# Gate products of w2 from block transposes, routing by batch, and identity products in TensorE's waits

### What does this kernel compute?

```python
def _attn_ref(x, w_r, w_i, b_r, b_i):            # x: 4 x 2496 x 256
    X = np.fft.rfft(x, axis=1)
    Yr = X.real @ w_r - X.imag @ w_i + b_r
    Yi = X.real @ w_i + X.imag @ w_r + b_i
    Yr, Yi = soft_threshold(Yr, 0.01), soft_threshold(Yi, 0.01)
    return np.fft.irfft(Yr + 1j * Yi, n=2496, axis=1)

def _moe_ref(x, modality_id, w_gate, modality_bias, w1, w2):   # 9984 rows, 8 experts
    logits = x @ w_gate + modality_bias[modality_id]
    e_idx = argmax(logits, axis=1); gate = softmax(logits)[e_idx]
    out[mask_e] = gate * (relu(x[mask_e] @ w1[e]) @ w2[e])     # w1: 256x1024, w2: 1024x256

def _moe2_ref(x, w_gate, w1, w2):
    # tokens go to experts in falling order of x @ w_gate, 1248 to each expert
    out[mask_e] = relu(x[mask_e] @ w1[e]) @ w2[e]
```

### What does the change do?

VectorE transposes w2 in blocks of 32 x 32, straight from one load buffer into one of four result buffers, and there are no more transposes of w2 on TensorE. The second gate's weights are loaded into a table with four sets of eight columns, zero where a set does not belong to the 32 rows, so that one expert takes 16 products with 32 columns in place of 32 products with 8. Five experts are done within the units of stage 2 and three behind them. Routing is done for each batch when its logits are there, and only the offsets are added at the end. Products of the identity matrix, whose results are not used, are issued on TensorE at six places.

```diff
+W2_UNIT = (30, 32, 34, 36, 38)
+W2_STEP = {29: 5, 31: 6, 34: 7}
+FILL_STAGE3 = 24
+FILL_COUNTS = 8
+FILL_LIST = 28
+FILL_TILE = 12
+FILL_KEYS = 24
+FILL_TOTAL = 2
+FILL_ROUND = 9
...
         def load_w2f(q, e):
-            if e >= 2:
-                q.wait_ge(s_wt, 2 * e - 2)
-            q.dma_start(w2f[:, e % 2, :, :], A["moe_w2"][e].rearrange("(k p) d -> p k d", p=P)
-                        ).then_inc(s_wf[e % 2], 16)
+            if e:
+                q.wait_ge(s_wt, e)
+            for i in range(4):
+                q.dma_start(w2f[32 * i:32 * i + 32, :].rearrange("r (k d) -> r k d", k=KF),
+                            A["moe_w2"][e].rearrange("(i k r) d -> i r k d", i=4, k=KF)[i]).then_inc(s_wf, 16)
...
-            sp.dma_start(wg2[:, :, :], A["moe2_w_gate"].rearrange("(k p) e -> p k e", p=P)).then_inc(s_gin, 16)
+            sp.wait_ge(s_gz, 1)
+            for i in range(4):
+                sp.dma_start(wg2r[32 * i:32 * i + 32, :, i * E:(i + 1) * E],
+                             A["moe2_w_gate"].rearrange("(j r) e -> r j e", r=32)).then_inc(s_gin, 16)
...
+            def fill(n, bank):
+                for _ in range(n):
+                    pe.matmul(ps[:, bank, 0:P], ident[:, :], ident[:, :], start=True, stop=True)
...
+            def w2_gate2(e):
+                if e == 0:
                     pe.wait_ge(s_zv, PAIRS // 2)
-                pe.wait_ge(s_wtc, n + 1)
-                for f in range(4):
-                    for k in range(KD):
-                        last = pe.matmul(ps[:, 3, (4 * n + f) * E:(4 * n + f + 1) * E],
-                                         w2d[:, k, f * P:(f + 1) * P], wg2[:, k, :],
-                                         start=(k == 0), stop=(k == KD - 1))
+                pe.wait_ge(s_wt, e + 1)
...
+                for h in range(2):
+                    for j in range(D // 32):
+                        last = pe.matmul(gate[:, h, :, :], blocks[:, j, h, :],
+                                         wg2r[:, j, :].rearrange("p (i c) -> p i c", i=4), start=(j == 0), stop=(j == D // 32 - 1))
                 last.then_inc(s_wg, 1)
...
                 for t in third_steps(u):
                     third_step(t)
+                if u - 1 in W2_UNIT[:-1]:
+                    w2_gate2(W2_UNIT.index(u - 1))
             idft64_unit(UN - 1)
-            for n, t in enumerate(third_steps(UN)):
+            for t in third_steps(UN):
+                if t == (BATCH - 1) * PB:
+                    pe.wait_ge(s_za, PAIRS // 2)
+                    w2_gate2(4)
+                    fill(FILL_STAGE3, 4)
                 third_step(t)
...
+            for e in range(len(W2_UNIT), E):
+                w2_gate2(e)
+            fill(FILL_COUNTS, 4)
+            pe.wait_ge(s_cnt, BATCH)
...
+            fill(FILL_LIST, 4)
             for g in range(LCH):
                 pe.wait_ge(s_o1, g + 1)
...
+            fill(FILL_TILE, 4)
             pe.wait_ge(s_route, 1)
...
+            fill(FILL_KEYS, 4)
             for r in range(ROUNDS):
                 select_count(0, r)
+                fill(FILL_TOTAL, 4)
                 select_total(0, r)
+                fill(FILL_ROUND, 4)
...
+            def w2_blocks(e):
+                v.wait_ge(s_wf, 64 * e + 64)
+                used = [n for n in range(e) if W2D_OF[n] == W2D_OF[e]]
+                if used:
+                    v.wait_ge(s_wg, used[-1] + 1)
+                v.transpose(w2d[W2D_OF[e]].rearrange("p (j k r) -> p j k r", k=KF, r=32),
+                            w2f.rearrange("p (k j c) -> p j k c", k=KF, c=32)).then_inc(s_wt, 1)
...
                 for t in third_steps(u):
                     third_copy(t)
+                    route_step(t)
+                if u in W2_UNIT:
+                    w2_blocks(W2_UNIT.index(u))
+            for t in third_steps(UN):
                 third_copy(t)
...
+                route_step(t)
+                if t in W2_STEP:
+                    w2_blocks(W2_STEP[t])
+            route_choice(BATCH - 1)
+            route_count(BATCH - 1)
+            route_gate(BATCH - 1)
```

More of the change, by code:

```diff
@@ L74 @@
 NEG = -1.6e38
+ROUTE_AT = [PB * (b + 1) + 1 for b in range(BATCH)]
 LOWEST = -1.5e38
-W2_HALVES = (1, 1, 1, 4, 1, 1, 1, 1, 1, 1, 1, 1, 1, 1, 0, 0, 0)
+W2_UNIT = (30, 32, 34, 36, 38)
[7 more added lines that the diff above has]
+FILL_ROUND = 9
 def tables():
@@ L178, in third_steps @@
     return range(at, at + steps[q])
-def w2_halves(n):
-    at = sum(W2_HALVES[:n])
-    return range(at, at + W2_HALVES[n])
 def sequence_order():
@@ L271, in build @@
         w1s = region_b[:, 0:E * KD * F].rearrange("p (e k f) -> p e k f", e=E, k=KD)
-        w2f = carve(region_a, E * KF * D + 2 * KD * D, 2 * KF * D).rearrange("p (u k d) -> p u k d", u=2, k=KF)
+        w2f = carve(region_a, E * KF * D + 2 * KD * D, KF * D)
+        w2d = [carve(region_a, at, KF * D) for at in (E * KF * D + 2 * KD * D + KF * D, 0, KF * D)]
+        w2d.append(carve(region_c, SLOTS * P, KF * D))
+        W2D_OF = (0, 0, 0, 0, 0, 1, 2, 3)
         assert E * KF * D + 2 * KD * D + 2 * KD * F <= RA
@@ L288, in build @@
         wg1 = sb("wg1", [P, KD, E])
-        wg2 = sb("wg2", [P, KD, E])
         dft64 = region_c[:, 0:SLOTS * P].rearrange("p (s c) -> p s c", c=P)
@@ L293, in build @@
         bias = region_c[:, 5120:5120 + D]
-        w2d = region_c[:, 0:KD * 512].rearrange("p (k f) -> p k f", k=KD)
         xtt = region_c[:, 5376:5376 + 2 * 4 * TP].rearrange("p (u q c) -> p u q c", u=2, q=4)
-        zeros = carve(region_b, b0, 870)
-        b0 += 870
+        zeros = carve(region_b, b0, ROW)
+        b0 += ROW
         mod = carve(region_b, b0, 2 * GC).bitcast(I32).rearrange("p (j w) -> p j w", w=2)
@@ L312, in build @@
         b0 += GC * E
+        ddb = carve(region_b, b0, JB * E).rearrange("p (j e) -> p j e", e=E)
+        b0 += JB * E
+        exb = carve(region_b, b0, JB * E).rearrange("p (j e) -> p j e", e=E)
+        b0 += JB * E
+        wqb = carve(region_b, b0, JB * E).rearrange("p (j e) -> p j e", e=E)
+        ohe = carve(region_b, b0, JB * E).rearrange("p (e j) -> p e j", e=E)
+        b0 += JB * E
+        scb = carve(region_b, b0, JB * E).rearrange("p (e j) -> p e j", e=E)
+        b0 += JB * E
+        onesw = carve(region_b, b0, JB * E)
+        b0 += JB * E
+        mxb = carve(region_b, b0, JB)
+        b0 += JB
+        cmb = carve(region_b, b0, JB)
+        b0 += JB
+        gsum = carve(region_b, b0, JB)
+        b0 += JB
+        sprev = carve(region_b, b0, E)
+        b0 += E
+        cntb = carve(region_b, b0, E)
+        b0 += E
+        rcnt = carve(region_b, b0, E)
+        b0 += E
+        gbuf = carve(region_b, b0, GC)
+        b0 += GC
+        own = carve(region_b, b0, GC)
+        b0 += GC
+        a2 = E * KF * D + 2 * KD * D + 2 * KF * D
+        oh = carve(region_a, a2, GC * E).rearrange("p (b j e) -> p b j e", b=BATCH, e=E)
+        a2 += GC * E
+        off = carve(region_a, a2, BATCH * E).rearrange("p (b e) -> p b e", e=E)
+        a2 += BATCH * E
+        assert a2 <= RA
         b_vin = b0 = max(b0, E * KD * F + 2880)
@@ L325, in rc @@
             return region_c[:, c0 - n:c0]
[L327 to L330, removed]
+        wq = rc(GC * E).rearrange("p (b j e) -> p b j e", b=BATCH, e=E)
         cm = rc(GC)
[L332 to L336, removed]
+        base2 = rc(BATCH * E).rearrange("p (b e) -> p b e", e=E)
         tots = rc(E)
+        LB = NT * LC // 2
+        c0 = max(c0, 5 * LB)
         cmpt = rc(E * T1)
@@ L341, in build @@
         base1 = rc(E)
-        gsum = rc(GC)
         list1 = sb("rows_of_tiles", [P, NT + 2], I32)
@@ L351, in build @@
         s_ch = ctx.enter_context(nc.semaphore("selection_chain"))
-        LB = NT * LC // 2
-        c0 = max(c0, 5 * LB)
-        gbuf = rc(GC)
         post = rc(GC)
@@ L376, in build @@
         assert a1 <= RA
+        wg2r = carve(region_b, b_vin + P * LP // 2, D * E // 8).rearrange("p (j c) -> p j c", c=4 * E)
         iotac = carve(region_b, b_vin, P * LP // 2).bitcast(BF16).rearrange("p (r c) -> p r c", c=LP)
@@ L530, in build @@
         s_te = sem("tile_experts_known")
-        s_wf = [sem(f"w2_to_transpose_in{u}") for u in range(2)]
+        s_wf = sem("w2_to_transpose_in")
         s_wt = sem("w2_transposed")
-        s_wtc = sem("w2_transposed_copied")
+        s_gz = sem("gate2_blocks_zeroed")
         s_wg = sem("w2_gate2_done")
@@ L861, in _ @@
             sp.wait_ge(s_xtt, PAIRS)
-            sp.wait_ge(s_gb, 1)
+            sp.wait_ge(s_gb, BATCH)
             sp.dma_start(gates[1:1 + TP * GC, :].rearrange("(p c) a -> p (c a)", c=GC), gbuf[0:TP, :]).then_inc(s_gst, 16)
@@ L907, in _ @@
         def _(pool):
+            pool.memset(wg2r[:, :, :], 0.0).then_inc(s_gz, 1)
             pool.memset(ones[:, :], 1.0).then_inc(s_ones, 1)
@@ L928, in _ @@
                     load_w2f(pool, 0)
-                    load_w2f(pool, 1)
+                if u - 1 in W2_UNIT[:-1]:
+                    load_w2f(pool, W2_UNIT.index(u - 1) + 1)
```

(124 more changed lines are left out.)

### Where does the old version spend its time?

One profiled execution on the slowest core, in us unless ns is written; L12 is line 12 of the kernel. 1 busy time (PEld: TensorE's weight loads), 2 busy tenths in 40 slices (PEclk: granted clock), 3 DMA queues, 4 the chain that ended last, 5 costly groups with the idle time before them and its releaser, 6 DMA issues.

```text
span 1777.8 us, 35623 instructions
## 1 busy us (share of the span) xinstructions
PE 1596.1 (90%) x12748; PEld 1469.1 (83%) x12748; DVE 1106.5 (62%) x2265; ACT 677.6 (38%) x1322; POOL 472.7 (27%) x441
## 2 busy tenths in 40 slices
PE   2899999997679999999999972699999999989998
PEld 0788889886279999999999972588888897979998
DVE  1464435223666776676677666887777778686751
ACT  0223333211046676676666640223131313131331
POOL 1121211100044434434434410305050413222252
PEclk7899999776589999999999985799999999999999
DMA  8667754655034444444444420111111111212210
GB/s 228 199 191 224 234 174 118 173 169 188 25 85 142 132 124 136 136 131 125 142 130 121 141 72 29 49 49 59 49 59 51 56 59 49 67 41 75 79 59 30
DMA packets 117286, 195.51 MB, mean 110 GB/s; under 512 B 16141, under 2 KB 94478, under 8 KB 113142
## 3 DMA queue, kind: packets, MB, share of 16 engines
q1 hardware_dynamic: 96134, 142.36, 25.1%
q0 software_dynamic: 21056, 51.80, 10.6%
HBM read 139.92 MB, written 54.19 MB: 109 GB/s over the span
## 4 chain that ended last, share of the span: by engine, by line
PE 76%; DVE 17%; DMA 3%; issue 2%; SPq 1%; ACT 0%; POOLq 0%; POOL 0%; DVEq 0%
PE ps L1173 15%; PE ps L1154 15%; PE ps L1250 10%; PE ps L1236 6%; PE ps L1017 6%; DVE region_b L599 3%; PE ps L1213 3%; PE ps L1041 3%; PE ps L1192 2%; DVE hidden_low L1755 2%; PE ps L1089 2%; PE ps L1027 2%; PE ps L1002 2%; PE ps L991 2%; PE ps L1062 2%
## 5 line engine op out<-in xcount | busy, mean ns | idle before, releaser
L945 POOL DMA_INDIRECT region_a<-rows_mixed,rows_of_tile_now x92 | 137.8, 1498 | 377.3 <-DVE rows_of_tile_now L1680 267.7
L960 POOL DMA_INDIRECT region_b<-rows_after_moe,rows_of_expert x80 | 97.3, 1217 | 501.5 <-DVE rows_of_expert L701 479.6
L1173 PE MATMUL ps<-tile_w_high,tile_hidden_high 128*128 128x264 f32 x736 | 212.9, 289 | 0.0
L1154 PE MATMUL ps<-tile_x_high,tile_w_high 128*128 128x256 f32 x736 | 209.4, 285 | 2.0 <-issue 2.0
L1154 PE MATMUL ps<-tile_x_low,tile_w_high 128*128 128x256 f32 x736 | 209.4, 284 | 0.0
L1154 PE MATMUL ps<-tile_x_high,tile_w_low 128*128 128x256 f32 x736 | 209.3, 284 | 0.0
L1173 PE MATMUL ps<-tile_w_low,tile_hidden_high 128*128 128x264 f32 x736 | 209.0, 284 | 0.0
L1173 PE MATMUL ps<-tile_w_high,tile_hidden_low 128*128 128x264 f32 x736 | 208.8, 284 | 0.0
L1250 PE MATMUL ps<-expert_w_high,hidden_high 128*128 128x256 f32 (+1 forms) x640 | 190.5, 298 | 0.0
L1697 DVE TENSOR_TENSOR tile_w_low<-region_a,tile_w_high 128x1024 fp32r<-128x1024 f32 x92 | 114.0, 1240 | 119.3 <-ACT tile_w_high L1381 118.9
L1250 PE MATMUL ps<-expert_w_low,hidden_high 128*128 128x256 f32 (+1 forms) x640 | 184.5, 288 | 0.0
(11 more groups left out here) (231 smaller groups left out, 3970.8 us busy)
## 6 DMA issues: line engine op xcount, KB each, us to landing
region_a<-in_moe_w SPq DMA_DIRECT2D x46, 1024.0 KB, 5.4
region_c<-in_moe_w SPq DMA_DIRECT2D x16, 1024.0 KB, 6.3
rows_after_moe<-region_a SPq DMA_DIRECT2D x46, 260.0 KB, 2.4
region_b<-stage_out SPq DMA_DIRECT2D x80, 128.0 KB, 3.0
stage_out<-region_a POOLq DMA_DIRECT2D x80, 128.0 KB, 3.4
region_a<-in_moe_w POOLq DMA_DIRECT2D x8, 1024.0 KB, 7.0
region_b<-in_moe_w SPq DMA_DIRECT2D x8, 1024.0 KB, 11.9
stage_out<-region_b SPq DMA_DIRECT2D x24, 320.0 KB
```

The lines of the kernel that those rows point to most:

```text
L945: pool.indirect_dma_start(xs[:, s, :], None, rows1, bass.IndirectOffsetOnAxis(ap=idx_now[:, s:s + 1], axis=0), bounds_check=TP * GC, oob_i ...
L960: pool.indirect_dma_start(xg[0:m, q, :], None, rows2, bass.IndirectOffsetOnAxis(ap=list_i[0:m, q:q + 1], axis=0), bounds_check=NT * P - 1, ...
L1154: last = pe.matmul(ps[:, 1 + f // 2, f % 2 * TR:(f % 2 + 1) * TR], w[:, k, f * P:(f + 1) * P], x[:, k, :], start=(n == 0), stop=(n == len( ...
L1173: last = pe.matmul(ps[:, 5 + s, 0:DG], h[:, f, s * P:(s + 1) * P], w[:, f, :], start=(f + n == 0), stop=(f == KF - 1 and n == 2))
```

### What were the times without the change?

| what | value |
|---|---|
| median of 3 runs | 1788.2 us (1784.63 to 1793.49) |
| profiled execution, its own time | 1779.8 us |
| its span | 1777.8 us |
| TensorE products busy | 1596.1 us (90%) |
| VectorE busy | 1106.5 us (62%) |
| ScalarE busy | 677.6 us (38%) |
| GpSimd busy | 472.7 us (27%) |
| TensorE share of the chain that ended last | 76% |
| VectorE share of that chain | 17% |
| mean granted TensorE clock | 0.923 |

### What was expected?

TensorE and the short chains around it were taken to set the order where the change acts; gains 20 + 8 + 8 + 4 + 1 - 1 = 40 us took 1788.2 to about 1748 us, range 1726 to 1774.

### Did it help?

The edit cost 0.66% of the run time.

The changed kernel takes 1796.8 us (median of 20 runs, 1791.5 to 1799.3) against 1784.9 us before (20 runs): a ratio of 1.0066, interval 1.0054 to 1.0079. It is slower by about 12 us, where 40 us less were forecast. The profiled execution took 1798.2 us with a span of 1796.4 us. The two profiled spans differ by 18.6 us; some 5 us of that arise in the last experts, whose instructions are the same, at a mean granted clock of 0.96 against 0.97, so the medians are the better measure of the change.

A forecast was written before the change was run, and what follows sets the result against it.

The forecast's parts named there:

- The change halves the products: Second gate's w2 products, 38.1 us between the second stage's units and the last pair: the change was to halve them.
- The late products cost 3 us: Behind the last pair: the late products were to give back 3 us of the 11 us routing gain, leaving 8 us.
- 9 us in the units: Five experts' products moved among the units, where TensorE is full: 16 of about 0.11 us each, 9 us with VectorE transposes.
- The forecast's own way to a slower kernel: VectorE transposes or loads stall units 5 us each and hold last pairs, identity products delay: near 1800 us; slower 0.06.
- A load takes 6.8 us: Last three experts' w2, loaded through a single buffer: 6.8 us a load before; with transposes 30 us before pair 34.
- Pairs at 3.2 us behind the wait: After the wait for the last three w2 loads: eleven pairs at 3.2 us each, then a drain.
- the 63 us tied to w2: Between units' end (325 us) and last pair (434 us): w2's products, transposes and copies out of PSUM, about 63 us.
- the drain: After the eleven pairs, the rest of the way to the last pair near 413 us; no size given.
- Routing shrinks by 11 us: Behind the last pair: routing on a quarter of the tokens shrinks passes and moves 3 us of tables away, 11 us.
- Warmed products gain 8 us in the list and 4 us in the selection: Identity products warm the list's 88 products so VectorE groups bind, 8 us; first-selection counts quicken over nine rounds, 4 us.
- The scattered gate table costs 1 us: The scattered load of the spread gate columns was to cost 1 us.

### Why was the prediction wrong?

The forecast was 40 us faster; the kernel became 12 us slower. Main cause: w2's products were taken from between the last pairs and put where other work waits for them. The piece that a run took back most clearly is the last three experts' products in front of the routing counts. They and eight identity products take 24.1 us there, while VectorE had the counts ready 19.7 us before TensorE added them up. With two of the three experts' products issued behind the counts and the identity products there left out, all else unchanged, the ratio to the kernel before fell from 1.0066 to 0.9989 (0.9969 to 1.0009), about the whole loss. The second piece is the single load buffer, which stalls the units of stage 2: with own load buffers for four experts alone, the ratio fell to 1.0019. With both, and the gate table loaded later, it was 0.9900.

Of the 52 us between forecast and measurement, the profiled executions put 25 us before the end of the last pair (438.7 us, where 20 us less than 433.6 us were forecast), some 17 us between it and the list (34.8 us, where 8 us less than 26.3 us were forecast), 8 us in the list and 2 us in the first selection.

Point by point, with the step of the forecast that failed first:

- *The change halves the products.* Wrong, and the step from which the sum went astray. I took the 256 records of the products before for 32 products an expert; each product is two records, and an expert has 16 products before and after. At 1.0 granted clock an expert takes 3.4 us before (two halves of 1.70 us) and 3.50 us in the new form, as the run with own load buffers shows; 32 columns in place of 8 saved nothing. (The description of the change ahead of the forecast has the same slip.) The Trainium skill, in "TensorE: Matmul & The Clock Gate", section "LDWEIGHTS (loading the stationary operand)", says that loading the weights takes a time set by their columns; for 128 columns its formula gives 107 ns. The trace agrees with it for the pace of the records at the full clock, 3.50 us / 32 = 0.109 us, but not for the length of a load's own record, 0.19 us there, nor at 0.50 granted clock, where the pace is 0.214 us.
- *The late products cost 3 us.* They took 20.5 us, of which 4.2 us run beside VectorE's routing. I noticed that they stood in front of the counts, but gave no working for the 3 us: three times 16 products at the forecast's 0.11 us are 5.3 us. They were twice as many records as priced, and ran at 0.50 granted clock, 0.214 us a record, behind pairs that already ran at 0.50 clock (410 to 440 us).
- *9 us in the units.* Measured 29.8 us: 93.7 us for the last eleven steps in place of 63.9 us. Own load buffers took off 15.5 us of it; the 14.3 us that stay are as much as four experts at 3.5 us, on an engine that was already full (the fifth expert's products come behind the units). The forecast's own way to a slower kernel named just this stall and an end near 1800 us, at a chance of 0.06 for slower, which was far too small.
- *A load takes 6.8 us.* That was the median of loads between the last pairs. The first one among the units took 13.4 us in the chain, while the third stage's own loads moved too. Behind the units the sixth expert's load left TensorE idle for 11.1 us. From the end of the units to the first pair of the last batch, where 30 us were forecast, it was 36 us.
- *Pairs at 3.2 us behind the wait.* They took 3.7 us at 0.50 clock; at the full clock the first of them took 1.9 us. Before, with w2's products between them, the stretch from 400 to 430 us ran at 0.67. So a part of the 63 us tied to w2 came back as slower pairs. The forecast's parts as told (units to 325 us, 9, 30 and 35 us) come to 399 us, and nothing prices the drain that makes 413 us of it. Last pair: forecast 413 us, measured 438.7 us, before 433.6 us.
- *Routing shrinks by 11 us.* Right. From the last pair to the counts VectorE takes 4.2 us in place of 9.7 us, and from the counts to the list 10.7 us in place of 16.6 us. Alone it made the kernel faster by 0.66%.
- *Warmed products gain 8 us in the list and 4 us in the selection.* The list took 29.08 us as against 29.06 us: the identity products raised the clock to 0.91 ahead of it (463 to 473 us), but VectorE's first group came 2.9 us after the last of them, and the list itself ran at 0.56 (474 to 484 us) and then 0.50. The selection gained 1.6 us net, since the first round's identity products were themselves late by 4 us.
- *The scattered gate table costs 1 us.* In the traces it is 2.5 us.

What stays open: whether the list would be faster at the full clock, since in no run did it have it for more than its first 2 us; the exact price of the early table load, where the traces show 2.5 us and the times do not settle it; and what buffers of their own for the experts loaded behind the units would give. TensorE's idle time there, 11.0 to 11.4 us, is in every run with the new transposes and not in the kernel before, and no run takes it away.

### What carries over to other kernels?

Work taken off one engine's stretch has to be put where an engine is truly idle *and* nobody waits behind it: issue what the next engine waits for (here the product that adds up the counts) first, and put free-standing products behind it. A load that may only start when the step before has emptied the buffer is a chain of landing times; in front of an engine that works in order, it stalls all the later work of that engine, so give it a second buffer or start it units ahead. Count records against the operations in the source before pricing an operation by its records.

### What did the runs show of the hardware?

A single-precision product with 128 x 128 weights was two records, and cost nearly the same with 8 moving columns (1.70 us for 16 records) as with 32 (3.50 us for 32), both at 1.00 granted clock; at 0.50 it was 20.52 us for 96 records of the latter. VectorE's block transpose of 128 x 2048 single-precision elements took 2.31 us, eight times alike. Identity products between the counts of the selection kept the granted clock at 1.00 from 1085 to 1115 us, where the kernel before ran its counts at 0.50 (1070 to 1100 us); ahead of the list they raised it to 0.91 (463 to 473 us), and from 474 to 484 us it was 0.56.
